# Rows stored once with both gates, the choice in the row number, and the third expert's weights behind the fourth gather

### Which function is being tuned?

```python
def _attn_ref(x, weight_gen):            # x (2, 3584, 192), weight_gen (2, 3584, 8, 7)
    w = softmax(weight_gen, axis=-1)     # written out in the reference
    ...
    out = np.einsum('bshk,bskhg->bshg', w, x_unf)

def _moe_ref(x, w_gate, w_noise, noise, w1, w2):
    noisy_logits = x @ w_gate + np.log1p(np.exp(x @ w_noise)) * noise
    top2 = np.argpartition(-noisy_logits, 2, axis=1)[:, :2]
    top2_w = softmax(np.take_along_axis(noisy_logits, top2, axis=1))
    for e in range(E):
        for k in range(2):
            mask = top2[:, k] == e
            h = np.maximum(x[mask] @ w1[e], 0.0)
            out[mask] += top2_w[mask, k, None] * (h @ w2[e])

def _moe2_ref(x, expert_emb, tau, w1, w2):
    logits = normalized(x) @ normalized(expert_emb).T / tau
    expert_idx = np.argmax(logits, axis=1)
    gate_w = softmax(logits)[np.arange(N), expert_idx]
    for e in range(E):
        mask = expert_idx == e
        h = np.maximum(x[mask] @ w1[e], 0.0)
        out[mask] = gate_w[mask, None] * (h @ w2[e])
```

### What was edited?

1. `token_rows0` has N rows of 194 elements and not 2N rows of 193: each group of rows is stored once, and both gates of a token stand behind its row. They are written with one column store of pairs of elements in place of two of single elements.
2. A (token, choice) pair is coded as 2 x token + choice. The row to gather is the code without its lowest bit; the lowest bit becomes a pair of masks. GpSimd multiplies the two gathered gates by the masks and adds them, in place of copying one gate. It waits for the full list of numbers before the first of these.
3. In the second mixture the SyncE queue waits for the gathers of four blocks, and no longer for the gate column alone, before it loads the third expert's weights.
4. In the second routing the subtraction of the best score stands behind the cast of the one-hot choice, and no longer in front of it.
5. The second mixture's gate is kept in `gate_sum` and not in `gate[0]`.

```diff
-ROW = 193
+ROW = 194
@@
-                  for m, rows in enumerate((CHOICES[0] * N, N + DUMP_ROWS))]
+                  for m, rows in enumerate((N, N + DUMP_ROWS))]
@@
-        gate = [sb(f"gate{k}", [P, T]) for k in range(2)]
+        gate_pair = sb("gate_pair", [P, T, 2])
+        gate = [gate_pair[:, :, k] for k in range(2)]
@@
+        gate_kept = sb("gate_kept", [P, HALVES, 2])
+        choice_mask = quad_codes[:, :, 0:2]
@@ the SyncE queue
-                for k in range(CHOICES[0]):
-                    sp.dma_start(tile_rows(token_rows[0], k * T + g * GROUP, GROUP)[:, :, 0:D], stage[g % 2][:]).then_inc(rows_stored[g % 2], 16)
+                sp.dma_start(tile_rows(token_rows[0], g * GROUP, GROUP)[:, :, 0:D], stage[g % 2][:]).then_inc(rows_stored[g % 2], 16)
@@
-            for k in range(CHOICES[0]):
-                sp.dma_start(tile_rows(token_rows[0], k * T, T)[:, :, D:D + 1], gate[k][:].unsqueeze(2),
-                             allow_slow_non_contiguous=True).then_inc(gates_stored[0], 16)
+            sp.dma_start(tile_rows(token_rows[0], 0, T)[:, :, D:D + 2], gate_pair[:],
+                         allow_slow_non_contiguous=True).then_inc(gates_stored[0], 16)
@@
             sp.wait_ge(gathered[1], 3 * 16 * HALVES)
-            sp.dma_start(tile_rows(token_rows[1], 0, T)[:, :, DS:DS + 1], gate[0][:].unsqueeze(2),
+            sp.dma_start(tile_rows(token_rows[1], 0, T)[:, :, DS:DS + 1], gate_sum[:].unsqueeze(2),
                          allow_slow_non_contiguous=True).then_inc(gate_column_in, 16)
-            sp.wait_ge(gate_column_in, 16)
+            sp.wait_ge(gathered[1], 4 * 16 * HALVES)
@@ GpSimd
-                gp.memset(quad_scale[:, i:i + 1], float(1 << i))
-            gp.iota(row_code_i[:], [[P, CHOICES[0] * T]], base=CODE_MIN, channel_multiplier=1).then_inc(consts_step, 1)
+                gp.memset(quad_scale[:, i:i + 1], float(1 << CHOICES[0] * i))
+            gp.iota(row_code_i[:].rearrange("p (k t) -> p k t", k=CHOICES[0]), [[1, CHOICES[0]], [CHOICES[0] * P, T]], base=CODE_MIN, channel_multiplier=CHOICES[0]).then_inc(consts_step, 1)
@@ take_gates
-                    gp.tensor_copy(gate_ring[:, bass.ds(at if isinstance(n, int) else pool.snap(at), HALVES)].unsqueeze(2),
-                                   x_slots[:, :, ROWS[m] - 1:ROWS[m]]).then_inc(gates_taken[m], 1)
+                    to = gate_ring[:, bass.ds(at if isinstance(n, int) else pool.snap(at), HALVES)].unsqueeze(2)
+                    if m == 0:
+                        gp.tensor_tensor(gate_kept[:], x_slots[:, :, D:D + 2], choice_mask[:, bass.ds(n * HALVES, HALVES), :], ALU.mult).then_inc(gate_masked, 1)
+                        pool.wait_ge(gate_masked, n + 1)
+                        pool.sem_inc(pool_tick, 1)
+                        gp.tensor_tensor(to, gate_kept[:, :, 0:1], gate_kept[:, :, 1:2], ALU.add).then_inc(gates_taken[0], 1)
+                    else:
+                        gp.tensor_copy(to, x_slots[:, :, DS:DS + 1]).then_inc(gates_taken[1], 1)
@@
                     if m == 0:
+                        pool.wait_ge(ids_ready[0], 2)
                         take_gates(g - 1)
@@ VectorE
-                    step(v.tensor_scalar(q["id_code"], q["id_bits"].bitcast(I32), 16, None, ALU.logical_shift_right))
-                    ins = v.tensor_scalar(gather_rows[:, at], q["id_code"], float(-CODE_MIN), 0.0, ALU.add, ALU.max)
+                    step(v.tensor_scalar(q["id_code"], q["id_bits"].bitcast(I32), 17, None, ALU.logical_shift_right))
+                    ins = v.tensor_scalar(gather_rows[:, at], q["id_code"], float(-CODE_MIN // CHOICES[0]), 0.0, ALU.add, ALU.max)
@@
-                    step(v.tensor_scalar(q["id_second"], gather_rows[:, 0:cols], N - 0.5, float(N), ALU.is_gt, ALU.mult))
-                    step(v.tensor_tensor(q["id_row"], gather_rows[:, 0:cols], q["id_second"], ALU.subtract))
+                    step(v.tensor_scalar(q["id_part"], q["id_bits"].bitcast(I32), 16, 1, ALU.logical_shift_right, ALU.bitwise_and))
+                    step(v.tensor_scalar(choice_mask[:, 0:cols, 0], q["id_part"], 0.0, None, ALU.is_equal))
+                    step(v.tensor_copy(choice_mask[:, 0:cols, 1], q["id_part"]))
+                    step(v.tensor_copy(q["id_row"], gather_rows[:, 0:cols]))
@@
-            step(v.tensor_tensor(r["noisy"][:], scores, best[0][:].unsqueeze(2).to_broadcast([P, T, E]), ALU.subtract))
+
+            def below_best():
+                step(v.tensor_tensor(r["noisy"][:], scores, best[0][:].unsqueeze(2).to_broadcast([P, T, E]), ALU.subtract))
@@
-            positions(1)
+            positions(1, below_best)
```

More of the change, by code:

```diff
@@ L262, in attention_moe_moe @@
         y_scaled = sem("y_scaled")
+        gate_masked = sem("gate_masked")
         score_w_ready = sem("score_w_ready")
@@ L452, in _ @@
             for b in range(B):
-                sp.dma_start(gate_rows[b * S:(b + 1) * S].rearrange("(p j) o -> p (j o)", p=P), gate[0][:, b * J:(b + 1) * J]).then_inc(gates_stored[1], 16)
+                sp.dma_start(gate_rows[b * S:(b + 1) * S].rearrange("(p j) o -> p (j o)", p=P), gate_sum[:, b * J:(b + 1) * J]).then_inc(gates_stored[1], 16)
             sp.wait_ge(gathered[1], 3 * 16 * HALVES)
-            sp.dma_start(tile_rows(token_rows[1], 0, T)[:, :, DS:DS + 1], gate[0][:].unsqueeze(2),
+            sp.dma_start(tile_rows(token_rows[1], 0, T)[:, :, DS:DS + 1], gate_sum[:].unsqueeze(2),
                          allow_slow_non_contiguous=True).then_inc(gate_column_in, 16)
-            sp.wait_ge(gate_column_in, 16)
+            sp.wait_ge(gathered[1], 4 * 16 * HALVES)
             with sp.Fori(2, E) as e:
@@ L656, in mixture @@
                 pool.sem_inc(pool_tick, 1)
-            mixture(0, [(rows_stored[u], 32 * (NG // 2)) for u in range(2)] + [(gates_stored[0], 16 * CHOICES[0])])
+            mixture(0, [(rows_stored[u], 16 * (NG // 2)) for u in range(2)] + [(gates_stored[0], 16)])
             mixture(1, [])
@@ L1046, in _ @@
             act.wait_ge(route_ask[0], 3)
-            sc.activation(gate[1][:], gate[1][:], ACT.Exp).then_inc(route_act[0], 1)
+            sc.activation(gate[1], gate[1], ACT.Exp).then_inc(route_act[0], 1)
             for e in (2, 3, 4):
@@ L1128, in finish_rows @@
                 if g >= 2:
-                    dve.wait_ge(rows_stored[u], 32 * (g // 2))
+                    dve.wait_ge(rows_stored[u], 16 * (g // 2))
                     dve.wait_ge(rows_turned, g - 1)
@@ L1351, in weigh_pairs @@
             def weigh_pairs():
-                v.tensor_tensor(gate[1][:], best[1][:], best[0][:], ALU.subtract).then_inc(route_ask[0], 1)
+                v.tensor_tensor(gate[1], best[1][:], best[0][:], ALU.subtract).then_inc(route_ask[0], 1)
             def finish_pairs():
                 dve.wait_ge(route_act[0], 5)
-                step(v.tensor_scalar(gate_sum[:], gate[1][:], 1.0, 1e-9, ALU.add, ALU.add))
-                step(v.reciprocal(gate[0][:], gate_sum[:]))
-                v.tensor_tensor(gate[1][:], gate[1][:], gate[0][:], ALU.mult).then_inc(gates_ready[0], 1)
+                step(v.tensor_scalar(gate_sum[:], gate[1], 1.0, 1e-9, ALU.add, ALU.add))
+                step(v.reciprocal(gate[0], gate_sum[:]))
+                v.tensor_tensor(gate[1], gate[1], gate[0], ALU.mult).then_inc(gates_ready[0], 1)
             positions(0, weigh_pairs, finish_pairs)
@@ L1382, in finish_best @@
                 step(v.tensor_scalar(gate_sum[:], gate_sum[:], 1e-9, None, ALU.add))
-                v.reciprocal(gate[0][:], gate_sum[:]).then_inc(gates_ready[1], 1)
-            positions(1)
+                v.reciprocal(gate_sum[:], gate_sum[:]).then_inc(gates_ready[1], 1)
+            positions(1, below_best)
             dve.wait_ge(x1_in[NG - 1], 16)
```

### Where does the old version spend its time?

One profiled execution on the slowest core, in us unless ns is written; L12 is line 12 of the kernel. 1 busy time (PEld: TensorE's weight loads), 2 busy tenths in 40 slices (PEclk: granted clock), 3 DMA queues, 4 the chain that ended last, 5 costly groups with the idle time before them and its releaser, 6 DMA issues.

```text
span 1148.8 us, 27408 instructions
## 1 busy us (share of the span) xinstructions
PE 1056.2 (92%) x7707; PEld 990.7 (86%) x7707; DVE 708.8 (62%) x1474; ACT 531.4 (46%) x1471; POOL 624.3 (54%) x761
## 2 busy tenths in 40 slices
PE   0989978999999999999999999990879999999997
PEld 0556438999999999999999999990679999999997
DVE  8999985556565555655655556445836465467663
ACT  2122464445454444544545445444835454456553
POOL 6888103555565555655555555551345555555554
PEclk9999999999999999999999999995889999999999
DMA  9656994225244252252522525238342231143611
GB/s 332 187 165 177 267 110 104 41 39 109 42 78 65 42 108 42 41 106 39 108 41 41 103 42 108 40 37 203 30 93 63 84 104 40 41 102 99 167 36 34
DMA packets 121939, 106.50 MB, mean 93 GB/s; under 512 B 45971, under 2 KB 111818, under 8 KB 121628
## 3 DMA queue, kind: packets, MB, share of 16 engines
q1 hardware_dynamic: 92316, 69.10, 25.4%
q0 software_dynamic: 29568, 36.73, 18.5%
HBM read 70.61 MB, written 35.73 MB: 93 GB/s over the span
## 4 chain that ended last, share of the span: by engine, by line
PE 79%; DVE 9%; DMA 5%; POOL 3%; issue 2%; ACT 1%; DVEq 0%; POOLq 0%; ACTq 0%; SPq 0%
PE banks L822 23%; PE banks L824 11%; PE banks L808 9%; PE banks L814 7%; PE banks L813 7%; PE banks L809 7%; PE banks L810 7%; DVE prods L1123 4%; DMA x_slots<-token_rows,gather_idx 2%; POOL prods L521 2%; PE banks L789 2%; PE banks L790 2%; PE banks L704 2%; ACT hi_rows L1028 1%; DMA token_rows<-gate 1%
## 5 line engine op out<-in xcount | busy, mean ns | idle before, releaser
L1339 DVE SCALAR_TENSOR_TENSOR h_lo<-banks,h_hi 128x256 fp32r<-128x256 f32 x736 | 312.1, 424 | 358.2 <-ACT h_hi L1009 353.2
L1009 ACT ACTIVATE h_hi<-banks 128x256 fp32r<-128x256 f32 x736 | 281.9, 383 | 441.1 <-PE banks L814 438.0
L822 PE MATMUL banks<-w_hl,h_hi 128*128 128x400 f32 (+1 forms) x1472 | 475.7, 359 | 1.3 <-DVE h_lo L1339 1.3
L824 PE MATMUL banks<-w_hl,h_lo 128*128 128x200 f32 (+1 forms) x1472 | 374.1, 254 | 0.0
L824 PEld LDWEIGHTS banks<-w_hl,h_lo 128*128 128x128 f32 x1472 | 280.8, 191 | 0.0
L822 PEld LDWEIGHTS banks<-w_hl,h_hi 128*128 128x128 f32 x1472 | 278.0, 189 | 1.8 <-issue 1.6
L533 POOL DMA_INDIRECT x_slots<-token_rows,gather_idx x188 | 188.0, 1000 | 112.5 <-POOL gather_idx L526 80.1
L576 POOL DMA_INDIRECT token_rows<-y_slots,store_idx x120 | 194.2, 1618 | 84.1 <-POOL store_idx L571 50.7
L808 PE MATMUL banks<-x_hi_a,w_hi 128*128 (+1 forms) x736 | 222.0, 302 | 1.7 <-DVE x_hl_b L1293 1.7
L813 PE MATMUL banks<-x_hl_b,w_hi 128*128 (+1 forms) x736 | 207.4, 282 | 0.0
L810 PE MATMUL banks<-x_lo_a,w_hi 128*128 (+1 forms) x736 | 207.4, 282 | 0.0
(11 more groups left out here) (194 smaller groups left out, 1133.4 us busy)
## 6 DMA issues: line engine op xcount, KB each, us to landing
raw<-in_moe_w SPq DMA_DIRECT2D x17, 768.0 KB
token_rows<-stage SPq DMA_DIRECT2D x28, 384.0 KB, 4.5
raw<-in_moe_w SPq DMA_DIRECT2D x17, 512.0 KB
raw<-in_moe_w SPq DMA_DIRECT2D x34, 256.0 KB
wide<-in_moe_w_turned SPq DMA_DIRECT2D x8, 768.0 KB, 12.2
token_rows<-zeros SPq DMA_DIRECT2D x14, 402.0 KB, 6.1
x_halo<-in_x SPq DMA_DIRECT2D x2, 2688.0 KB, 15.5
wide<-token_rows SPq DMA_DIRECT2D x14, 384.0 KB, 7.2
```

The source lines that it names most:

```text
L822: mm(y[:, i, 0:2 * WIDTH[m]], h_hi[:, c % HBUFS, t], w2_hl[u][:, c, :, 0:WIDTH[m]], start=c == 0, stop=False)
L824: ins = mm(y[:, i, 0:WIDTH[m]], h_lo[:, c % HBUFS, t], w2_hl[u][:, c, 0, 0:WIDTH[m]], start=False, stop=c == FC - 1)
L1009: sc.activation(h_hi[:, c % HBUFS, :], banks[:, c % HBANKS, 0:BLOCK], ACT.Relu).then_inc(h_hi_ready[m], 1)
L1339: v.scalar_tensor_tensor(h_lo[:, c % HBUFS, :], banks[:, c % HBANKS, 0:BLOCK], 0.0, h_hi[:, c % HBUFS, :].bitcast(F32), ALU.max, ALU.subtr ...
```

### What were the times without the change?

| | before |
|---|---|
| time, median of 3 runs | 1152.12 us (1150.19 to 1154.53) |
| profiled execution | 1150.6 us, span 1148.8 us |
| mean granted TensorE clock | 0.975 |
| TensorE matmul busy | 1056.2 us (92%) |
| VectorE busy | 708.8 us (62%) |
| ScalarE busy | 531.4 us (46%) |
| GpSimd busy | 624.3 us (54%) |
| moved by DMA | 106.50 MB, of which 35.73 MB written to HBM |

### What happened to the run time?

Change in run time: -1.0%.

| | before | after |
|---|---|---|
| time, median of 6 runs each | 1152.26 us (1150.19 to 1154.53) | 1140.54 us (1138.59 to 1142.17) |
| ratio after / before | | 0.990, 95% interval 0.9886 to 0.9914 |
| span of the profiled execution | 1148.8 us | 1138.7 us |
| packets moved by DMA | 121939 | 107363 |
| moved by DMA | 106.50 MB | 101.06 MB |

A forecast was written before the change was run, and what follows sets the result against it. TensorE has nearly no gaps in steady state, so only the mixtures' starts can gain: 3.0 + 0.5 - 0.4 + 4.0 + 0.8 + 0.65 = 8.6 us faster, 1143.5 us, range 1139.5 to 1149.0.

The forecast's parts named there:

- The fourth gather of the second mixture: Start of second mixture: with the third expert's weights behind it, this gather takes 3.5 us instead of 7.50; 4.0 us gained.
- 0.8 us from the clock: Second mixture, at the fourth gather, where the granted clock was 0.72: 0.8 us more gained from the clock.
- The first gather of the first mixture: Start of first mixture: queue free 4.5 us earlier, gather at 3 to 4 us instead of 7.08; 3 us gained.
- The cap: First mixture: folds and clock matmuls keep TensorE busy until about 172, so not all of the gather's gain counts.
- one gate store of pairs for two of single elements: First mixture: two column stores hold the queue 9.01 us and delay later loads; one of pairs has half the packets.
- Rows stored once in the attention stage: Attention stage: 5.5 MB less traffic, but VectorE sets the stage's end (9.87 of 10 us busy); nothing gained.
- 0.5 us from the clock in the first mixture: Start of first mixture: the clock falls to 0.75 behind TensorE's idle time; 0.5 us gained.
- -0.4 us for the masked gate: First mixture: one added GpSimd operation before the second gather, on the chain; about 0.4 us lost.
- 0.65 us for the subtraction: Second mixture's start: the 0.64 us subtraction goes under TensorE's rank matmuls; 0.65 us gained.
- The rival named in the forecast: Moved weights meet the fifth gather, first gather stays slow; about 1 us left, 1151 us; within 0.5% had 0.23.

### Why was the prediction right?

The forecast was 1143.5 us, 8.6 us faster; 11.7 us were measured (1152.26 to 1140.54 us). The main cause is that the change takes bulk traffic and small packets away from two gathers for which TensorE waits, one at the start of each mixture. With the third expert's weights moved behind the fourth gather and nothing else changed, the kernel took 1151.5 us against 1156.5 us. That gather's transfer took 2.59 us there, and 7.43 and 7.50 us in the two kernels with the old order on the same chip. With rows and gates stored once and neither of the two other edits, it took 1151.1 us against the same 1156.5 us. The subtraction alone gave 0.9 us, with an interval that includes zero. The three add up to 11.3 us. The whole change, run again on two other chips, gave 9.5 and 10.8 us.

Three words are used below. A fold is TensorE's product of an expert's second-layer weights (here the embedding weights) with the expert embeddings, six matmuls. The rank operand is what VectorE hands to the matmuls that rank the pairs in the first routing. Clock matmuls are products of constants that only keep TensorE busy.

Point by point:

- **The fourth gather of the second mixture: forecast 4.0 us, and 0.8 us from the clock.** The first part is right and a little small. TensorE's wait fell from 6.71 to 0.38 us and its transposition came 4.9 us sooner. The gather takes 2.6 to 2.7 us once nothing moves beside it, not the 3.5 us of the forecast. The clock part was met by luck: another 1.3 us came from the stretch after the wait, where the granted clock had been 0.57 to 0.72 and is 1.00 in this execution. In the changed kernel's two other traces TensorE still waits 2.46 and 4.80 us for this gather, because the gate column's store before it takes longer, and the clock falls to 0.57 and 0.50 as before. The Trainium skill, "TensorE: Matmul & The Clock Gate", section "HAM oscillation — how this bites in real kernels", tells of kernels in which a wait for a DMA costs the clock of the work behind it as well; these traces agree.
- **The first gather of the first mixture: forecast 3.0 us.** On the chip of the forecast TensorE's first transposition came 2.4 us sooner. The cap was seen rightly: TensorE was busy with folds and clock matmuls until 172.4 us. On another chip the same edit took 6.4 us out of the stretch from the rank operand to this transposition, for there the last embedding weights, too, had come 3.3 us late for TensorE, and the first gather had taken 9.95 us.
- **The cause of it: one gate store of pairs for two of single elements.** Right in the trace. With two gate stores put back, the queue was held for 7.25 us again, the first gather took 7.79 us and TensorE's first transposition came 4.1 us later. The medians showed 1.7 us of it, which those runs hardly tell from zero. With both halves of the storing put back the loss was 3.8 us and the transposition 5.7 us later.
- **Rows stored once in the attention stage: forecast nothing.** Right when taken alone: with every row stored twice again the median was 1.8 us lower than without, within the scatter. It does add to the delay where the gates are stored twice as well. That interaction was not in the sum.
- **0.5 us from the clock in the first mixture: wrong.** The granted clock still falls to 0.57, only 4 us later, with a wait of 1.81 us for the second gather ahead of it. That wait alone does not decide it: with rows and gates stored once and the two other edits taken back, the wait was 1.81 us too and the clock stayed at 1.00. What decides stays open.
- **-0.4 us for the masked gate: right.** The extra step takes 0.38 us in the trace; taking it off the chain together with the copy of the row numbers brought the second transposition 0.5 us closer to the first.
- **0.65 us for the subtraction: seen in the trace, not in the time.** The cast of the choice follows the first maximum after 3.28 us, and it was 3.95 us before.
- **Not foreseen: 1.2 us given back.** The first gather is issued 1.2 us later than before. Because the embedding weights come sooner, TensorE finishes its first folds sooner, idles for 2.51 us, and the next fold runs at a granted clock of 0.59, 4.45 us for 2.75 us. ScalarE makes the scaled one-hot rows, from which the gather's row numbers come, only after that fold. With eight matmuls on constants in the gap the fold took 2.75 us and the first gather was issued 1.3 us sooner after the rank operand.
- **The rival named in the forecast, that the moved weights would hit the fifth gather instead, did not come about.** They do run beside it, and its transfer took 3.59 us, but TensorE waited only 0.25 us for it.

The profiled executions differ by 10.1 us, and of these the forecast's terms can be checked. The first mixture gave 1.8 us at the start of the second routing, where 3.1 us were forecast. The subtraction gave 0.7 us (0.65). The fourth gather and the clock behind it gave 4.9 + 1.3 us (4.8). Another 1.4 us that the sum did not have came by the end of the gate column. Of those, 1.1 us are a store of 10.43 and not 11.54 us, which no edit is shown to cause: in eleven later traces on other chips, of kernels with and without the edits, the same store took 12.4 to 14.0 us. So terms too large and too small partly cancel, and the short store adds luck. The medians differ by 1.6 us more than the profiled executions, which is the scatter between executions.

### What carries over to other kernels?

Look for the few transfers that TensorE waits for at a change of stage, and ask which bulk loads and which stores of single elements share the DMA engines with them. Putting the bulk behind such a transfer cost one changed wait here and gave 5.0 us. Storing rows once and two single-element columns as one of pairs gave 5.4 us together; putting the two columns back lost 1.7 us by the medians, and putting both back lost 3.8 us. When something upstream becomes earlier, check whether TensorE now idles in front of the next dependent step, as the clock can take part of the gain back. Matmuls on constants in that gap and the masks taken off the chain made a version whose median was 4.5 and 1.8 us below the changed kernel's in two groups of runs.

### What did the runs show that was not expected?

- A column of 7168 single elements took 10.4 to 14.0 us to store, and it slows what runs beside it as well as what waits for it. A gather issued 1.2 us after such a store took 12.12 us, and 2.64 us without it beside. Starting the store 4 us earlier therefore gained nothing (1144.8 against 1144.0 us). The Trainium skill, "DMA: Bandwidth & Descriptors", section "Issuing engines are not separate DMA queues", says that DMAs run on the same 16 DMA engines whichever engine issued them; the trace agrees, as the store came from SyncE's queue and the gather from GpSimd's.
- The same edit is worth a different amount on different chips. Storing once took 2.6 us out of the stretch from the rank operand to the first transposition on one chip (40.9 to 38.2 us) and 6.4 us on another (45.1 to 38.7 us; a second trace of the old storing there has 44.9 us). The new kernel's stretch is nearly the same on all, 37.8 to 38.7 us; it is the old one that varied.
- TensorE was granted the lower of its two clock levels (1.2 and 2.4 GHz) after an idle stretch of only 2.51 us; the granted clock from 136 to 140 us is 0.59 on average. Four more traces with 2.4 to 2.5 us idle at this place also show a low clock behind it (0.57 to 0.78 from 136 to 140 us), and with matmuls in the gap it is 1.00. A wait of 1.81 us elsewhere was followed by 0.57 in one trace and by 1.00 in another, so the length of the idle stretch is not all that counts.
